# SyncE issues the third and fourth weight chunk only when unit 1's x has been summed

## What was changed

Ahead of the loads of the chunks 2 and 3 (the third and fourth) SyncE now waits until units 0 and 1 have been summed into x. No load changes its place in SyncE's order, size or destination.

```diff
             load_half(1, 0)
             load_half(0, 1)
             load_half(1, 1)
+
+            e.wait_ge(x_summed, 2 * WINS)
             load_chunk(2)
             load_chunk(3)
 
```

## The computation

```python
# attention: out_up comes from q, k, v averaged over 4 tokens, out_local from a band of 7 keys
mask = np.abs(pos[:, None] - pos[None, :]) < 4
x = (out_up + out_local).transpose(0, 2, 1, 3).reshape(1152, 512)
...
h = np.maximum(x @ w_in, 0.0)            # w_in 512 x 2048
x = (s * (h * h) + b) @ w_out            # w_out 2048 x 512
...
p = domain_probs / (domain_probs.sum(-1, keepdims=True) + 1e-09)
for e in range(4):                       # w1[e] 512 x 1024, w2[e] 1024 x 512
    out += p[:, e:e + 1] * (np.maximum(x @ w1[e], 0.0) @ w2[e])
```

## The kernel as it stood

| What | Value |
|---|---|
| Time, median of 3 runs (lowest, highest) | 634.76 us (634.05, 634.89) |
| Time of the profiled execution | 633.86 us |
| Its span in the trace | 632.1 us |
| TensorE (PE) busy | 617.6 us, 98% of the span |
| VectorE, ScalarE, GpSimd busy | 281.4, 236.4, 243.3 us |
| Chain that ended last | PE 96%, VectorE 2%, ScalarE 1%, DMA 1%, issue 1% |
| SyncE's issues of the third and fourth chunk | begin at 7.80 and 8.50 us |
| SyncE's next issue (the second batch's keys) | begins at 31.39 us |

### Its profile

The page is one execution under the profiler, slowest core; times in us unless marked ns, Lnnn a source line. Parts: engine busy times, 40 slices in busy tenths (PEclk is TensorE's granted clock), DMA queues, the critical chain, the costliest instruction groups (busy, mean ns, idle before and its releaser), DMA issues.

```text
span 632.1 us, 11294 instructions
## 1 busy us (share of the span) xinstructions
PE 617.6 (98%) x4754; PEld 573.6 (91%) x4754; DVE 281.4 (45%) x477; ACT 236.4 (37%) x443; POOL 243.3 (38%) x210
## 2 busy tenths in 40 slices
PE   4999999999999999999999999999999999999997
PEld 3699999999999999999888999888999888999886
DVE  7465663534354233656332356332455332455332
ACT  4765563334334324445221244320344420344220
POOL 5575460010004315775720185620286610384000
PEclk9999999999999999999999999999999999999999
DMA  9794310100000014001000410100420000300111
GB/s 299 269 324 152 77 58 1 52 31 2 1 1 1 1 33 167 34 35 34 33 1 0 167 51 18 35 0 5 163 67 1 34 1 20 147 34 2 51 50 50
DMA packets 9206, 39.53 MB, mean 63 GB/s; under 512 B 1196, under 2 KB 1324, under 8 KB 7604
## 3 DMA queue, kind: packets, MB, share of 16 engines
q1 hardware_dynamic: 9012, 38.70, 17.9%
q10 hardware_dynamic: 144, 0.12, 0.1%
HBM read 36.45 MB, written 2.36 MB: 61 GB/s over the span
## 4 chain that ended last, share of the span: by engine, by line
PE 96%; DVE 2%; ACT 1%; DMA 1%; issue 1%; SPq 0%; DVEq 0%; ACTq 0%
PE banks L789 31%; PE banks L712 28%; PE banks L679 15%; PE banks L699 15%; PE banks L588 1%; PE banks L639 1%; PE banks L651 1%; PE banks L601 1%; PE banks L617 1%; DMA q_in<-q_dram 1%; PE banks L824 0%; PE banks L610 0%; PE banks L626 0%; PE banks L671 0%; PE banks L584 0%
## 5 line engine op out<-in xcount | busy, mean ns | idle before, releaser
L712 PE MATMUL banks<-t_form,a_form 128*128 128x288 f32 x768 | 117.7, 295 | 0.0
L789 PE MATMUL banks<-w_hi,eg_hi 128*128 128x512 f32 x288 | 112.1, 389 | 0.0
L789 PE MATMUL banks<-w_hi,eg_lo 128*128 128x512 f32 x288 | 112.1, 389 | 0.0
L789 PE MATMUL banks<-w_lo,eg_hi 128*128 128x512 f32 x288 | 112.0, 389 | 0.0
L712 PEld LDWEIGHTS banks<-t_form,a_form 128*128 128x128 f32 x768 | 107.3, 188 | 0.0
L679 PE MATMUL banks<-x,w_hi 128*128 128x384 f32 x376 | 98.1, 342 | 0.2 <-DVE g_lo L1290 0.2
L712 PE MATMUL banks<-b_form,a_form 128*128 128x288 f32 x576 | 92.1, 295 | 0.7 <-ACT m_sum L1004 0.7
L712 PEld LDWEIGHTS banks<-b_form,a_form 128*128 128x128 f32 x576 | 81.8, 188 | 1.2 <-ACT m_sum L1004 0.9
L1023 ACT ACTIVATE eg_hi<-h 128x1024 fp32r<-128x1024 f32 x36 | 38.2, 1061 | 118.8 <-PE banks L789 118.8
L679 PEld LDWEIGHTS banks<-x,w_hi 128*128 128x128 f32 x376 | 67.3, 188 | 1.6 <-issue 0.9
L1288 DVE SCALAR_TENSOR_TENSOR banks<-g_full,consts,banks 128x384 f32<-128x384 f32 x48 | 29.9, 622 | 79.1 <-ACT g_full L1063 78.9
(11 more groups left out here) (115 smaller groups left out, 840.1 us busy)
## 6 DMA issues: line engine op xcount, KB each, us to landing
a_raw<-w_dram SPq DMA_DIRECT2D x16, 512.0 KB, 3.3
w_lo_full<-w_dram SPq DMA_DIRECT2D x4, 2048.0 KB, 8.2
w_raw<-w_in_dram SPq DMA_DIRECT2D x3, 1024.0 KB
w_raw<-w_out_dram SPq DMA_DIRECT2D x3, 1024.0 KB
v_buf<-vwin_dram SPq DMA_DIRECT2D x12, 216.0 KB
q_in<-q_dram SPq DMA_DIRECT2D x6, 384.0 KB, 5.7
out_dram<-acc SPq DMA_DIRECT2D x6, 256.0 KB, 2.0
v_tok<-vtok_dram SPq DMA_DIRECT2D x1, 1280.0 KB, 10.0
```

Of the source, the lines that this page charges most:

```text
L712: mm = e.matmul(bank_of(u, which), w, m, start=start and k == 0 and j == 0, stop=k == KB // 2 - 1 and j == 2, skip_group_check=True)
L789: mm = e.matmul(bank, a[:, f, :], w[:, f, :], start=(f == 0 and j == 0), stop=(f == E_BLOCKS - 1 and j == 2))
```

## Forecast, written ahead of the run

TensorE, busy for 98% of the span, was taken to bound the kernel. The later loads cost nothing and 0.9 us of its two early gaps returns, giving 633.9 us, between 632.7 and 635.3 us 8 times in 10.

## Timing with the edit

Slower: a run takes 0.67% more time than it did.

The kernel became slower: 638.97 us (median of 6 runs, 638.07 to 640.02) against 634.62 us before (6 runs, 634.05 to 634.89). The ratio is 1.0067 with a 95% interval of 1.0052 to 1.0081. The profiled execution took 638.3 us, with a span of 636.5 us.

What follows compares the result with a forecast made beforehand.

Steps and rivals of the forecast that it cites:

- Nothing is lost there: Chunks land near 33 us, before ScalarE's split at 37.87 us; next loads land 1 to 2 us later, at no cost.
- The DMA engines fall idle earlier: Before 28 us, without the two chunks, the full DMA engines fall idle some 5 us earlier.
- Two thirds of TensorE's two early gaps: TensorE's "issue" gaps while the DMA engines are loaded: of 1.32 us together, 0.9 us comes back.
- The rival that it named: At 27.5 to 33 us, instructions late in TensorE's 116 small products cost 1.3 us, giving 636.1 us; chance of slower 0.15.

## Looking back

### Why the prediction was wrong

It forecast 633.9 us, with a range of 632.7 to 635.3 us; the time was 638.97 us, slower by 0.67%.

The step that failed is "Nothing is lost there": the loads' new stretch stood in the sum at nothing, as they land before their data are needed. They did land in time, but TensorE's own instructions came late among them, and that cost 3.47 us of waiting and 1.46 us of slow clock.

The main cause of the loss: the delayed 2 MB of weights flow while TensorE's next block of instructions has to come, so the 16 KB packet with it begins at 32.5 instead of 29.7 us. TensorE stands for 3.64 us instead of 0.17 us, and comes out of it with half the clock for 3.4 us, which costs another 1.46 us (0.26 + 1.20). An earlier start gives back 0.46 us. The sum is 4.47 us, against 4.4 us between the spans. Two other chunks issued at that place, with the third and fourth early, took 638.61 us with a gap of 3.18 us; the third and fourth chunk issued later still, behind TensorE's short products at 30 to 32 us, took 634.67 us, though TensorE then lost 0.59 us to a late chunk. So what cost the changed kernel its 4.4 us is the loads' stretch of time, and not the weights' lateness. With two of three spare products ahead of the gap left out, that is 4 matmul instructions, the gap moved on by 4 of the 24 products in which it lies, so it belongs to a place in the instruction stream.

Point by point:

- "Nothing is lost there", since the chunks come in time: the chunks did come in time, as said; they flowed from 27.3 to about 33 us. ScalarE had no wait for them, and the loads behind them landed 1.4 us (keys, 7.2 against 5.8 us from issue) and 2.0 us later (queries, 8.2 against 6.2 us), as forecast, at no cost. The step failed in that it asked only for whom the data come too late, and not what else uses the DMA engines in the stretch into which the loads move.
- The DMA engines fall idle earlier: right. They moved 4 GB/s at 24 to 26 us, where they had moved 369.
- Two thirds of TensorE's two early gaps (0.53 and 0.79 us, at 21 and 27 us) come back, 0.9 us: only half of that came. The gap of 0.79 us went, the gap of 0.53 us stayed, and 0.46 us were left when the scores of unit 2 began (the profile of the changed kernel left the first gap 0.27 us later, at 21.73 against 21.46 us, and gained 0.73 us behind it). With the chunks issued behind those scores, out of the way, even this was no gain, as the gap at the next block was then 0.90 instead of 0.17 us.
- The rival that it named, late instructions in the short products at 30 to 32 us: this was the right mechanism, at the right place, but held for unlikely (0.15) and sized at 1.3 us by the gaps seen before. Those gaps came in stretches with loads too, but the size to take was another: how long a 16 KB packet can be held up by 2 MB that start ahead of it. In these two traces it began 2.8 us later (32.5 - 29.7), on top of a block that had come just in time, with 0.17 us to wait. A warning stood in the trace before: TensorE used up that block, 127 matmuls with their weight loads, in 4.3 us (27.56 to 31.86 us), and the next one wasn't quite ready though the DMA engines were idle from 29 us on.
- The clock wasn't in the sum at all. TensorE's granted clock fell to 0.50 behind 3.6 us without work, and the 24 products that followed took 5.64 instead of 4.44 us. With one chunk delayed alone the gap was 1.18 us in the profiled execution, the clock stayed at 1.00 and they took 4.43 us; that kernel took 634.66 us.

What stays open: at which point the packet is held up, and what asks for it. With idle DMA engines it didn't come earlier when TensorE had passed the block before earlier (30.0 us with the chunks behind the scores, against 29.7 us in the kernel before). In both it begins some 1.2 us after VectorE ends the sum into x that TensorE's products in that block read (25.98 + 2.52 = 28.50 us before, 26.38 + 2.52 = 28.90 us there). A wait for that sum may hold the request back; no run tests it. The page "DMA: Bandwidth & Descriptors" of the Trainium skill (section "Queues, rings and completion order") says that each DMA engine takes turns between the queues that have work for it, a packet at a time. That would let one packet of instructions wait behind a few of the loads. The profile has the packet on queue 8 and the loads on queue 1; no run here shows what it stood behind.

### What to carry to other kernels

Before loads are moved into a stretch where the DMA engines are idle, look there for instruction packets in the DMA view and for gaps that the chain puts down to "issue" in the middle of a run of products without waits. Where an engine works off a block of instructions in a few microseconds, as with short products, the next block is urgent: keep large loads out of that stretch, or move fewer bytes into it, for here 1 MB in place of 2 MB left 1.18 of the 3.64 us and, in the profiled execution, kept the clock. A gap on TensorE costs more than its length once the clock falls behind it: 3.47 us of waiting cost another 1.46 us here.

### What was not expected of the hardware

The places at which TensorE stops in this stretch lie 127 matmul records with their weight loads apart, and at the last of them it goes on 2.3 to 2.5 us after the 16 KB instruction packet begins, in the profiles of both kernels and of all four variants, on idle and on full DMA engines alike. The early gaps end likewise: in the kernel before, packets that begin at 19.0 and 25.1 us are followed by TensorE's going on at 21.46 and 27.56 us, 2.5 us later. What the loads change is when the packet begins, by up to 3.2 us (32.9 us with other chunks in the same place, against 29.7 us before). A gap of 3.2 to 3.6 us was followed by 3.4 us at a granted clock of 0.50 in the changed kernel, and by the same slow stretch with other chunks (5.97 us for the 24 products) and with fewer instructions (5.79 us); gaps of 0.90 and 1.18 us weren't.
